# Inverting the row sums ahead of the masks, instead of behind them, on VectorE in a banded attention stage

## What was changed

In the loop of VectorE over pairs and steps, the call of `invert` is put ahead of the call of `mask_group`. `invert` waits for the exponentials of the group before (`exp_done`); `mask_group` waits for the scores of its own group (`scores_done`). The other engines have the same instructions in the same order, and the number of instructions is the same.

```diff
@@ -702,12 +702,12 @@
                 invert(0, 1)
                 for p in range(PAIRS):
                     for m in range(NG):
-                        if p < LAST:
-                            mask_group(p + 1, m)
                         if m == 0:
                             invert(p, 2)
                         elif p < LAST:
                             invert(p + 1, m - 1)
+                        if p < LAST:
+                            mask_group(p + 1, m)
                         copy_turned(p, 2 * m + 1)
                         if m == 0 and p > 0:
                             x_low(p - 1)
```

## The computation

```python
# attention
scores = scale * np.matmul(q, k.transpose(0, 1, 3, 2))
rel = pos[:, None] - pos[None, :]
keep = (pos[None, :] < n_sink) | ((rel >= 0) & (rel < window))
scores = np.where(keep, scores, -1000000000.0)
scores = scores - np.max(scores, axis=-1, keepdims=True)
a = np.exp(scores)
a = a / (np.sum(a, axis=-1, keepdims=True) + 1e-09)
x = np.matmul(a, v)                      # laid out as 1536 x 512
# first block: 512 -> 2048 -> 512
h = np.maximum(x @ w_in, 0.0)
x = h * h @ w_out
# second block: 512 -> 1024 -> 512
h = x @ w_in2
solu = h * softmax(h)
out = (layer_norm(solu) * g_ln) @ w_out2
```

## Where the time went without the edit

| | before |
|---|---|
| median of 3 runs | 499.74 us (499.67 to 499.98) |
| profiled execution, its time / its span | 499.74 us / 497.9 us |
| TensorE matmuls, busy | 488.5 us, 98% of the span |
| VectorE, busy | 283.4 us, 57% |
| ScalarE, busy | 248.8 us, 50% |
| GpSimd, busy | 107.1 us, 22% |
| chain that ended last | PE 95%, DVE 2%, ACT 1%, DMA 1% |
| 48 to 60 us: PE / DVE / ACT / POOL busy | 12.00 / 9.64 / 10.37 / 6.91 of 12.00 us |
| granted TensorE clock | 1.00 throughout |

### One profiled run, no edit

How to read it: one execution, slowest core, us unless ns; L and a number is a source line. 1 busy time by engine, 2 the same in 40 slices (tenths; PEclk the granted TensorE clock), 3 DMA queues, 4 the chain that set the end, 5 groups by cost and what they waited for, 6 DMA issues and landing times.

```text
span 497.9 us, 7291 instructions
## 1 busy us (share of the span) xinstructions
PE 488.5 (98%) x2494; PEld 392.8 (79%) x2494; DVE 283.4 (57%) x678; ACT 248.8 (50%) x539; POOL 107.1 (22%) x129
## 2 busy tenths in 40 slices
PE   6999999999999999999999999999999999999997
PEld 3666767788888888888888888888888888888885
DVE  5788877358676354334435433444497666666651
ACT  3978878433443453344345334434356555545441
POOL 1866667049998000000000000000000000000000
PEclk9999999999999999999999999999999999999999
DMA  6768821170000000000000000000000000000001
GB/s 198 289 244 313 313 87 36 28 313 0 0 0 0 0 1 1 0 0 0 0 1 0 0 0 0 0 0 2 0 1 22 22 21 21 21 21 21 21 27 58
DMA packets 10136, 25.93 MB, mean 52 GB/s; under 512 B 3200, under 2 KB 5248, under 8 KB 8832
## 3 DMA queue, kind: packets, MB, share of 16 engines
q1 hardware_dynamic: 10112, 25.64, 14.0%
HBM read 22.48 MB, written 3.15 MB: 51 GB/s over the span
## 4 chain that ended last, share of the span: by engine, by line
PE 95%; DVE 2%; ACT 1%; DMA 1%; POOL 0%; issue 0%; DVEq 0%
PE ps L1006 26%; PE ps L1021 26%; PE ps L1056 13%; PE ps L1035 13%; PE ps L897 4%; PE ps L935 4%; PE ps L904 4%; PE ps L1042 2%; PE ps L943 2%; DMA limits_raw<-in_limits 1%; DVE probs L669 1%; POOL probs L394 0%; ACT probs L472 0%; DVE w_in_lo L772 0%; ACT pt_sb L479 0%
## 5 line engine op out<-in xcount | busy, mean ns | idle before, releaser
L524 ACT ACTIVATE ps<-ps 128x512 f32<-128x512 f32 x48 | 27.9, 582 | 141.5 <-PE ps L1006 141.5
L781 DVE CAST act_hi<-act_sq 128x512 fp32r<-128x512 f32 x48 | 21.5, 448 | 128.0 <-ACT act_sq L529 125.1
L1006 PE MATMUL ps<-x_hi,w_in_hi 128*128 128x512 f32 x192 | 75.0, 391 | 0.1
L1006 PE MATMUL ps<-x_lo,w_in_hi 128*128 128x512 f32 x192 | 74.7, 389 | 0.0
L1006 PE MATMUL ps<-x_hi,w_in_lo 128*128 128x512 f32 x192 | 74.7, 389 | 0.0
L1021 PE MATMUL ps<-act_hi,w_out_hi 128*128 128x512 f32 x192 | 74.7, 389 | 0.0
L1021 PE MATMUL ps<-act_hi,w_out_lo 128*128 128x512 f32 x192 | 74.7, 389 | 0.0
L1021 PE MATMUL ps<-act_lo,w_out_hi 128*128 128x512 f32 x192 | 74.7, 389 | 0.0
L394 POOL TENSOR_TENSOR probs<-probs,row_inv 128x512 f32<-128x512 f32 (+1 forms) x48 | 45.6, 972 | 31.9 <-DVE row_inv L682 31.9
L472 ACT ACTIVATE probs<-probs,neg_max 128x272 f32<-128x272 f32 (+2 forms) x96 | 46.6, 493 | 7.5 <-DVE neg_max L669 7.4
L1006 PEld LDWEIGHTS ps<-x_hi,w_in_hi 128*128 128x128 f32 x192 | 36.0, 188 | 8.1 <-issue 0.8
(11 more groups left out here) (97 smaller groups left out, 843.2 us busy)
## 6 DMA issues: line engine op xcount, KB each, us to landing
w_in_raw<-in_w_in SPq DMA_DIRECT2D x4, 1024.0 KB, 5.1
w_out_raw<-in_w_out SPq DMA_DIRECT2D x4, 1024.0 KB, 7.0
k_sb<-in_k_t SPq DMA_DIRECT2D x8, 408.0 KB, 5.1
q_sb<-in_q_t SPq DMA_DIRECT2D x8, 384.0 KB, 4.2
v_sb<-in_v SPq DMA_DIRECT2D x16, 192.0 KB, 3.9
out<-out_sb SPq DMA_DIRECT2D x12, 256.0 KB, 2.0
w_in_raw<-in_w_in SPq DMA_DIRECT2D x1, 2048.0 KB, 8.2
w_out_raw<-in_w_out SPq DMA_DIRECT2D x1, 2048.0 KB, 12.6
```

The lines of the kernel that those rows point to most:

```text
L524: nc.scalar.activation(ps[:, H_BANK + u, :], ps[:, H_BANK + u, :], ACT.Relu).then_inc(relu_done, 1)
L781: dve.tensor_copy(act_hi[:, u, :], act_sq[:, u, :]).then_inc(act_hi_done, 1)
L1006: last = mm(ps[:, H_BANK + u, :], w[:, u, c, :], x[:, c, t * TILE1:(t + 1) * TILE1], start=(c == 0 and m == 0), stop=(c == DC - 1 and m == 2))
```

## A guess before measuring

TensorE was taken to set the pace of the attention stage, at 9.82 us a pair. A loss of 0.5 to 0.7 us on each of 7 pairs, 3.5 to 5 us, gave 504.0 us, range 500.6 to 508.0.

## On the chip

New time over old: 1.0107, so slower.

The changed kernel takes 505.12 us (504.92 to 505.44, 4 runs) against 499.71 us for the kernel before beside it: the ratio is 1.0107, with a 95% interval of 1.0094 to 1.0119. It is slower by 5.4 us, and the measured time lies inside the stated range of 500.6 to 508.0 us.

What follows compares the result with a forecast made beforehand.

Steps and rivals of the forecast that it cites:

- The stall in each pair: Attention stage: scores' second half waits for banks the late masks still read, about 0.5 us; 0.5 to 0.7 us per pair.
- The delay of the masks: VectorE, attention stage: masks wait for the last exponential and the inverses, starting at about 58.95 instead of 57.88, 1.07 us later.
- The second chain: Attention stage: later exponentials delay the next masks, and the copy behind masks delays value products; about 10.3 us for a pair.
- the late copy: VectorE's copy after the masks comes late for the next step's value products; part of the chain of about 10.3 us.
- The term that was too small: Attention stage total: 0.5 to 0.7 us on each of 7 pairs, 3.5 to 5 us; nothing behind the stage changes.
- The other side: Rival, attention stage: earlier inverses remove most of TensorE's 6.1 us waits for GpSimd, masks fit the slack; 496 us; faster 0.07.

## Review

### Why the prediction was right, and where it was too small

The start of the sink products in each pair gives the time from pair to pair, in us. "Last masked" is the step from the sixth pair to the seventh; in it the last masks are made and no scores of a further pair are left. The step to the eighth and last pair is 10.56 us before and 10.57 us after. A pair has three steps, 0 to 2; in step 1 the second group of the next pair is masked and its third group scored.

| kernel | first pair at | first to second | middle pairs, each | last masked | median |
|---|---|---|---|---|---|
| before | 24.18 | 10.45 | 9.82 | 8.82 | 499.7 to 499.9 |
| changed | 24.71 | 11.24 | 10.48 | 10.29 | 505.12 |
| inverses ahead in step 1 only | 25.05 | 11.05 | 10.42 | 9.42 | 504.05 |
| inverses ahead in steps 0 and 2 only | 24.50 | 10.76 | 9.86 | 9.67 | 501.18 |
| wait alone ahead of the masks | 24.48 | 10.46 | 10.16 | 10.02 | 502.61 |
| first piece of step 1 masked ahead | 24.46 | 10.61 | 9.82 | 9.52 | 500.68 |
| step 1 only, its scores later | 24.56 | 10.66 | 9.99 | 9.33 | 501.55 |
| changed, its scores later | 24.70 | 11.24 | 10.48 | 10.29 | 504.84 |

**The main cause.** The inverses wait for exponentials, and in VectorE's one queue that wait now holds back the masks, whose scores were ready: in step 1 they had been written by 60.05 us, and the masks began at 61.52. The masks of step 1 are the ones that matter most: TensorE may not write the scores of the third group before those masks have read the banks, so each of the middle pairs takes 10.48 us instead of 9.82. With the inverses ahead in step 1 alone the kernel took 504.05 us, 4.3 us more than before; with them ahead in steps 0 and 2 alone it took 501.18 us, 1.4 us more. Late scores hold up all of TensorE's work behind them. The Trainium skill says as much on the page "PSUM — Partial Sum Buffer", section "Engine vs sequencer instructions": the queues of VectorE, ScalarE and GpSimd are strict first in, first out, and matmuls start in program order. The traces agree: in the changed kernel VectorE is idle 0.63 us ahead of the inverse with the masks behind it, and the weight loads of the scores are idle 0.72 (0.39 before) and 0.42 us in every middle pair.

**The stall in each pair** was put at 0.5 to 0.7 us and is 10.48 - 9.82 = 0.66 us. The delay of the masks held too. They were to start 1.07 us later; measured against the start of the transposes in the same step they start 1.54 us behind (61.52 against 59.98) instead of 0.53 us (57.88 against 57.35), 1.01 us later. From value products to scores takes 62.35 - 61.00 = 1.35 us and not 59.39 - 58.38 = 1.01, and the scores take 0.26 us longer: 0.60 of the 0.66 us. One part was missing. The prediction let the scores start on time and only their second half wait; the first half waited too, for the 0.34 us. Its own numbers say so: masks from 58.95 on, 0.36 us each, leave the first two banks free at about 59.67, behind the 59.39 at which the scores were to start.

**The wait and the operations.** With only the wait put ahead of the masks, and the inverses left behind them, the kernel took 502.61 us and the period was 10.16 us. So the wait alone costs 0.34 of the 0.66 us, and the two small operations standing behind it and ahead of the masks add 0.32. The prediction had put both in the 1.07 us and was right to. With the wait alone, the scores start within 0.08 us of their place and the second half waits 0.26, which is the picture that the prediction drew; it is the two operations that make the first half wait for most of its 0.34 us.

**The second chain.** The prediction also added up a chain through exponentials, masks and the late copy, and found about 10.3 us. A chain of that kind is real and a little longer: with TensorE's scores of the third group issued later, out of the way of the late masks, the whole change still took 504.84 us at a period of 10.48 us, and its longest chain runs through ScalarE, VectorE and TensorE in turn, with two waits of masks behind inverses behind exponentials in each round. Where only step 1 had the inverses ahead, that chain has just one such wait, and the same move of the scores brought the time from 504.05 to 501.55 us. So two limits lie within hundredths of each other in the changed kernel, and taking away either one alone brings next to nothing in the middle pairs: 10.48 us with only the scores moved, 10.42 with only step 1 changed. The two chains are two ways between the same points. From the first masks of step 1 to the scores of step 2 it is 55.26 - 51.88 = 3.38 us over TensorE's scores and products in the changed kernel, and 55.23 - 51.84 = 3.39 us over exponentials, inverses and masks where the scores were moved; the other 7.09 us of the round (scores and products of step 2 on TensorE, copies and exponentials on ScalarE, inverses and two masks) are the same. The closing part of the chain differs from the sum in the prediction: it had the late copy ahead of the value products in the middle pairs, and the trace shows the scores behind the first masks of step 2 there. The copy ends the wait in the last masked pair only.

**The term that was too small.** Seven pairs at 0.5 to 0.7 us gave 3.5 to 5 us, and 504.0 us in all; the measured loss is 5.4 us. The four middle pairs give 4 x 0.66 = 2.6 us. The first pair gives 0.53 and the step to the second 0.79 us. The last masked pair gives 10.29 - 8.82 = 1.47 us: it has the same wait for the banks, and because no scores of a further pair are left to fill TensorE while the copy goes behind the late masks, TensorE is idle another 0.66 us until that copy is done. Together 5.4 us. The line of that wait in the changed kernel:

```profile
87.78 0.44 PE L935 MATMUL ps<-pt_sb,v_sb 128*64 128x128 f32 x4 [0.66 <-DVE pt_sb L688]
```

The size was taken from one middle pair for all seven, and the last one has less to hide behind. Why the first two pairs lose 1.3 us was not taken apart by a run; the trace shows TensorE idle 0.95 us at 28.35, between these two, for masks of step 0, where the timeline of before has no idle time.

**The other side** was a time of about 496 us: the 6.1 us in which weight loads of the transposes wait for GpSimd's rows would be real waits of TensorE, and earlier inverses would take them away. It did not come, though the inverses do come earlier: GpSimd starts 61.68 - 61.19 = 0.49 us behind the last exponential, and before it was 59.78 - 58.57 = 1.21 us. The 6.1 us were hardly a loss of TensorE. Its matmuls idle for GpSimd once, 0.7 us at the start of the stage (0.6 in the changed kernel). In a middle pair they ran without a gap there (scores until 57.43, transposes from 57.35), and the gap in the weight loads is the same 0.36 us in the changed kernel, whether the row names GpSimd or "issue" as its end. As the waits for GpSimd fell from 6.1 to 4.2 us, those put down to "issue" rose from 1.4 to 2.8. These are weight loads of the changed kernel:

```profile
59.98 0.86 PEld L904 LDWEIGHTS ps<-identity,probs 128*128 128x128 f32 x8 [0.36 <-POOL probs L394]
...
63.73 0.64 PEld L904 LDWEIGHTS ps<-identity,probs 128*128 128x128 f32 x6 [0.36 <-issue]
```

**How little would do.** With the masks of the first of two pieces, two masks of four, put back ahead of the inverses in step 1, and everything else as changed, the period is 9.82 us again and the time 500.68 us. The inverses of that step come early even so (GpSimd starts 0.50 us behind the last exponential); what is lost is only at both ends, 0.70 us of it in the last masked pair.

### What to carry to other kernels

Ahead of moving an operation forward in an engine's queue, look at what it waits for, and at who needs the operations that it is moved in front of. A result that comes earlier is worth nothing if its user has slack (here GpSimd, 0.7 us earlier for no gain), while of 1 us of delay to an operation that frees a buffer, what exceeds the slack lands on the bounding engine, here 0.66 us in each pair. Count the slack in the pairs at the ends of a loop on their own. And look for a second chain that would stay after a fix of the first: here it had the same length, to hundredths of a microsecond.

### What the runs showed of the hardware

Two things were not expected. A weight load's idle time with an engine named behind it can be an ordinary gap: 0.36 us stood ahead of the transposes' weight loads behind scores in both kernels, with two different releasers, and the matmuls had no gap. And the place of the scores in TensorE's order has a price of its own. With the inverses ahead in step 1 only and the scores put between the two transposes, the scores ran without waiting to speak of (1.20 us for the eight, 1.19 before), and yet the period was 9.99 us and not 9.82. From the value products of step 1 to those of step 2 it is 62.52 - 59.31 = 3.21 us with the later place, and 61.42 - 58.38 = 3.04 us in the order of before, the same 0.17 us. What TensorE spends it on no run shows, and no run had the later place with the masks on time.
